# Half block of phase B: eight half tiles for results, w_out operands loaded in halves, and two more rows of g behind the stores

## The chip, the cores and the metric

One core of one Trainium2 chip runs the kernel. The metric is the time of one execution in microseconds (us). The kernel before took 1459.52 us (median of 3 runs, 1458.57 to 1460.76).

## The reference

The inputs are q, k, v of 8 x 8 heads of 576 positions and 64 dimensions, and six weight arrays, all float32.

1. Attention within chunks of 64 positions: softmax(q k^T / 8) v, reshaped to x of 4608 tokens x 512.
2. `a = x @ w1; b = x @ w2; y = (a * b @ w3) @ w_out`, with 512 to 1024 and back to 512.
3. `h = y @ w_in; g = max(h, 0) + alpha * min(h, 0); out = g @ w_out`, with 512 to 2048 and back to 512.

The change lies in step 3.

## The kernel before, in words

The tokens stand in 9 groups of 512. Every large product is made with fp32r operands, each split into a high and a low part, so that one product is three matmuls (lines 812, 813 and 816). The two products of step 3 use a Winograd form of 2 x 2 blocks: seven products j = 0 to 6 stand for eight. Each hidden product has 2 x 3 matmuls, each output product as well.

Phase B (step 3) has two parts. The **hidden part** makes g. It runs over `BLOCKS` = 5 blocks n; blocks 0 to 3 hold two groups of tokens, and the last, the **half block** (`n == LAST`), holds one group, cut into two halves of 256 columns. In each block it runs over 8 steps i in pairs (0,1), (2,3), (4,5), (6,7). TensorE takes, for j = 0 to 6, product j of both steps of the pair (14 products, 84 matmuls a pair). The other engines turn them into four results q of each step, in the order q = 0, 3, 1, 2, so there are 8 results a pair and 32 in the half block. The **output part** makes out = g @ w_out. Its row m = 8g + i takes the g of group g and step i: 7 products, 42 matmuls with 256 columns.

What a result passes through:

- DVE sums products into a tile `gt` (L1690: `u2`, `v`, `c22`, `c12`, `c21`).
- ACT's `parts` (L1366, L1367) writes the positive part into a tile `pos` and the negative part into `gt`. There are `POS` = 4 tiles `pos`, of 128 x 512 each; result k takes tile k mod 4, and in the half block it fills only 256 of the 512 columns. Before it writes, ACT waits until the store of result k - 4 has landed.
- DVE's `prelu` (L1733) adds -alpha times the negative part to `pos`.
- SP's `store_g` (L507) stores `pos` in `g_dram`, or `g_half` for the half block.
- ACT's `keep_p1` (L1349) of the next pair copies product 0 out of its bank; it waits for the `prelu` of q = 2 of the pair before, and TensorE's product j = 3 of the next pair waits for it.

What is made ready for the output part during the half block:

- `load_wo2(i)` (L1374, on ACT's DMA queue) loads the operand of w_out for step i, 1792 KB, from `wo_dram`. It goes into the place of the hidden weights of step i, so it waits for that step's last product. Two loads are issued together after `keep_p1` of the next pair; those of steps 6 and 7 after the last `parts`.
- `load_g(m)` (L540, on SP's queue) loads row m of g. It waits for a free one of 4 places (row m - 4 split by `g_lo`). `G_BEHIND` tells behind which stores of the half block rows 0 to 3 are loaded; the rest follow after all stores of the half block.
- For each row GpSimd makes four sums (`g_sums`, L788 to L793), ACT the high parts (`g_hi`, L1387) and DVE the low parts (`g_lo`, L1458). Rows 0 and 1 are made ready within the pairs (4,5) and (6,7), the others after the last result.

Every engine works in the order in which its instructions are written. SP's queue and ACT's queue feed the same 16 DMA engines.

Of the kernel before, what the change touches and what calls it, by code (L numbers as in the profile page):

```python
# [16 lines left out]
def attention_bilinear_prelu(  # L17
# [54 lines left out]
    G_BEHIND = {1: 0, 3: 1, 5: 2, 7: 3}  # L72
# [33 lines left out]
    with ExitStack() as ctx:  # L106
# [126 lines left out]
        xop_hi = [sem(f"xop_hi{j}") for j in range(OPS)]  # L233
        xop_lo = [sem(f"xop_lo{j}") for j in range(OPS)]
# [31 lines left out]
        yop_hi = [sem(f"yop_hi{j}") for j in range(OPS)]  # L266
        yop_lo = [sem(f"yop_lo{j}") for j in range(OPS)]
# [14 lines left out]
        g_stored = [sem(f"g_stored{i}") for i in range(POS)]  # L282
        alpha_negated = sem("alpha_negated")
# [52 lines left out]
        def operand(n, j):  # L336
            place = {B11: 0, T2: 2, T1: 1, B21: 1, T3: 0, B22: 2 if n == 0 else 0, T4: 1}[j]
            if n < LAST:
                return yop[j], yb[place][:, :, :]
            place, side = {B11: (0, 0), T2: (1, 0), T1: (0, HALF), B21: (2, 0), T3: (0, 0), B22: (2, HALF), T4: (2, 0)}[j]  # L340
            return yop_half[j], yb[place][:, :, side:side + HALF]

# [35 lines left out]
        def _(sp):  # L378
# [23 lines left out]
            def load_wab(f):  # L402
                if f == 4:
                    sp.wait_ge(xop_lo[T2], 1)
# [47 lines left out]
            def load_y(n, q):  # L452

                if n == LAST:
                    if q in (1, 3):
                        return
                    place = q
                else:
                    place = (0, 1, 1, 2)[q]
                if n == 0:  # L460
                    sp.wait_ge(prod_done[6], A_STEPS)
                    sp.wait_ge(w3o_lo_ready, FA)
                    sp.wait_ge(wo_stored[0], 16 * WO_FIRST)
                    if q == 2:
                        sp.wait_ge(yop_lo[T1], 1)
                        sp.wait_ge(t2_made, 1)
                elif q == 2 and n < LAST:
                    sp.wait_ge(yop_lo[T1], n + 1)
                    sp.wait_ge(t2_made, n + 1)
                elif place == 0:  # L470
                    sp.wait_ge(yop_lo[B22], n)
                    sp.wait_ge(yop_lo[T3], n)
                elif place == 1:
                    sp.wait_ge(yop_lo[T4], n)
                else:
                    sp.wait_ge(yop_lo[T2], n)
                    sp.wait_ge(t3_made, n)
                    sp.wait_ge(t4_made, n)
                if n == 1:
                    sp.wait_ge(wop_lo, STEPS)  # L480
                t, h = q % 2, q // 2
                sp.wait_ge(y_stored[t], 16 * (n + 1))
                sp.dma_start(yb[place][:, :, :], y_dram[2 * n + t][:, 2 * h:2 * h + 2, :]).then_inc(yb_loaded[place], 16)

            def load_b22(n):

                sp.wait_ge(yop_lo[T3], n + 1)
                sp.dma_start(yb[0][:, :, :], y_dram[2 * n + 1][:, 2:4, :]).then_inc(yb_loaded[0], 16)

            def load_w(i):  # L490
                if i >= 2:
                    sp.wait_ge(wop_lo, i - 1)
                elif i == 0:
                    sp.wait_ge(yop_lo[T3], 1)
                    sp.wait_ge(yop_lo[B11], 1)
                else:
                    sp.wait_ge(yop_lo[T2], 1)
                    sp.wait_ge(t3_made, 1)
                    sp.wait_ge(t4_made, 1)
                sp.dma_start(w_raw[i % 2][:, 0, :], w_in_out[i][:, 0:TOK]).then_inc(w_raw_loaded[i % 2], 16)  # L500
                sp.dma_start(w_raw[i % 2][:, 1, :], w_in_out[i + STEPS][:, 0:TOK]).then_inc(w_raw_loaded[i % 2], 16)

            def store_g(n, i, q):
                k = result(n, i - i % 2, i, q)
                dst = g_dram[n, i] if n < LAST else g_half[i]
                sp.wait_ge(g_made, k + 1)
                sp.dma_start(dst[:, q, :], pos[k % POS][:, 0:width(n)]).then_inc(g_stored[k % POS], 16)  # L507
# [17 lines left out]
            def load_g(m):  # L525

                g, i = divmod(m, STEPS)
                n, t = divmod(g, 2)
                if m < 4:
                    sp.wait_ge(prod_done[(3, 6, 4, 5)[m]], A_STEPS + STEPS * LAST)  # L530
                else:
                    sp.wait_ge(g_lo_ready, m - G_SLOTS + 1)
                for q in ((t, 2 + t) if n < LAST else range(4)):
                    k = result(n, i - i % 2, i, q)
                    sp.wait_ge(g_stored[k % POS], 16 * (k // POS + 1))
# [116 lines left out]
        def _(pool):  # L652
# [15 lines left out]
            def wab_sums(f):  # L668
                pool.wait_ge(wab_loaded[raw_set(f)], 16 * (f // 2 + 1 if f < 4 else f - 1))
                if f == 4:  # L670
                    pool.wait_ge(xop_lo[B22], 1)
# [6 lines left out]
            def x_t3(b):  # L678
                b11, _, _, _, t2 = x_blocks(b)
                pool.wait_ge(xt2_made, b + 1)  # L680
                pool.wait_ge(xop_lo[B11], b + 1)
                nc.gpsimd.tensor_tensor(b11, t2, b11, ALU.subtract).then_inc(xt3_made, 1)

            def x_t4(b):
                _, _, b21, _, t2 = x_blocks(b)
                pool.wait_ge(xt2_made, b + 1)
                pool.wait_ge(xop_lo[B21], b + 1)
# [33 lines left out]
            def early_sums(n):  # L721
# [10 lines left out]
                if n == 0:  # L732
                    pool.wait_ge(yop_lo[B22], 1)
                if n == LAST:
                    pool.wait_ge(yop_lo[T4], n)
                nc.gpsimd.tensor_tensor(t2, b22, b12, ALU.subtract).then_inc(t2_made, 1)

            def late_sums(n):
# [5 lines left out]
                pool.wait_ge(yop_lo[B11], n + 1)  # L744
                nc.gpsimd.tensor_tensor(b11, t2, b11, ALU.subtract).then_inc(t3_made, 1)
                pool.wait_ge(yop_lo[B21], n + 1)
                nc.gpsimd.tensor_tensor(b21, b21, t2, ALU.subtract).then_inc(t4_made, 1)

            def weight_sums(i):
# [4 lines left out]
                else:  # L754
                    pool.wait_ge(yop_lo[T4], 1)
# [54 lines left out]
        def _(pe):  # L810
# [70 lines left out]
            def a_product(s, j):  # L881
# [3 lines left out]
                if f == 0:  # L885
                    pe.wait_ge(xop_lo[j], n + 1)
# [77 lines left out]
            def hidden_product(n, i, j):  # L964
# [4 lines left out]
                if i == 0:  # L969
                    pe.wait_ge(yop_lo[j], n + 1)  # L970
# [32 lines left out]
            def output(g, i):  # L1003
                m = STEPS * g + i
                if g == 0:
                    pe.wait_ge(wo2_loaded[i], 16)
# [42 lines left out]
        def _(act):  # L1049
# [25 lines left out]
            def keep_x(n):  # L1075
                b, q = x_block(n // 2)
                act.wait_ge(heads_ready, n + 1)
                if b:

                    act.wait_ge(xop_lo[(T3, T1, T4, B22)[q]], b)  # L1080
# [9 lines left out]
            def x_hi(b, j):  # L1090
# [34 lines left out]
                nc.scalar.copy(dst[:, HI, :, :], src).then_inc(xop_hi[j], 1)  # L1125
# [78 lines left out]
            def ab_hi(m):  # L1204
                act.wait_ge(ab_loaded[m % AB_RAW], 16 * (m // AB_RAW + 1))
                if m == 0:

                    act.wait_ge(xop_lo[T4], BLOCKS)
                    act.wait_ge(xop_lo[B22], BLOCKS)
                    act.wait_ge(xop_lo[T3], BLOCKS)  # L1210
# [71 lines left out]
            def operand_hi(n, j):  # L1282
# [21 lines left out]
                nc.scalar.copy(dst[:, HI, :, :], src).then_inc(yop_hi[j], 1)  # L1304
# [46 lines left out]
            def parts(n, i, q):  # L1351
# [18 lines left out]
            def load_wo2(i):  # L1370
# [3 lines left out]
                act.dma_start(wo2[i][:, :, :, :].bitcast(F32), wo_dram[i]).then_inc(wo2_loaded[i], 16)  # L1374

            def g_hi(m):
                act.wait_ge(g_loaded[m % G_SLOTS], 16 * (m // G_SLOTS + 1))
                if m == 0:
                    for j in (B11, T2, T1, B21, T3, B22, T4):
                        act.wait_ge(yop_lo[j], BLOCKS)  # L1380
# [16 lines left out]
            for n in range(BLOCKS):  # L1397
                for pair in range(0, STEPS, 2):
# [39 lines left out]
            def out_copy(g):  # L1438
                act.wait_ge(prod_done[0], A_STEPS + STEPS * BLOCKS + g + 1)
                if g == 0:  # L1440
                    act.wait_ge(g_stored[1], 16 * (4 * STEPS * BLOCKS // POS))
# [14 lines left out]
        def _(dve):  # L1456
# [39 lines left out]
            def x_lo(b, j):  # L1496
                dst, src = x_operand(b, j)
                dve.wait_ge(xop_hi[j], b + 1)
                subtract(dst[:, LO, :, :], src, dst[:, HI, :, :]).then_inc(xop_lo[j], 1)
# [6 lines left out]
            def x_t2(b):  # L1506
# [3 lines left out]
                if b:  # L1510
                    dve.wait_ge(xop_lo[T2], b)
# [147 lines left out]
            def operand_lo(n, j):  # L1659
                dst, src = operand(n, j)  # L1660
                dve.wait_ge(yop_hi[j], n + 1)
                subtract(dst[:, LO, :, :], src, dst[:, HI, :, :]).then_inc(yop_lo[j], 1)
# [59 lines left out]
            def prelu(n, i, q):  # L1722
# [9 lines left out]
                one = pos[k % POS][:, 0:width(n)]  # L1732
# [15 lines left out]
            def out_sums(g):  # L1748
# [3 lines left out]
                if g == 0:  # L1752
                    for slot_of in range(POS):
                        dve.wait_ge(g_stored[slot_of], 16 * (4 * STEPS * BLOCKS // POS))
# [105 lines left out]
```

## Time and profile before

| | before |
|---|---|
| median of the runs | 1459.52 us |
| the profiled execution's own time | 1460.53 us |
| its span | 1458.7 us |
| mean granted TensorE clock | 0.984 |
| TensorE busy | 95% of the span |
| hidden part of the half block, first to last matmul | about 1012 to 1078 us |

The slices of the profile are 36.5 us long; the half block and the first rows of the output part lie in slices 29 to 31 of the 40 (1021 to 1131 us). An idle time in square brackets is that of the engine just before the instruction, with what ended it.

### The profile page before, as it was taken

What the parts mean: (1) busy time and instruction counts of PE and PEld (TensorE: products, weight loads), DVE (VectorE), ACT (ScalarE), POOL (GpSimd) and SP (SyncE); (2) the same over time, 40 slices, a digit from 0 to 9 for tenths busy, and PEclk for the clock granted to TensorE, in tenths of its full rate; (3) what the DMA queues carried; (4) which work ended last, traced back from release to release, by engine and by line L of the source; (5) the groups of instructions that cost most, each with busy time, mean ns of one, the idle gap of its engine ahead of it and who ended that gap; (6) DMA issues with size and microseconds to landing.
All of it is one profiled execution on the core that took longest, in us unless ns stands there. A gap on an engine that the chain in (4) does not pass through costs nothing.

```text
span 1458.7 us, 25062 instructions
## 1 busy us (share of the span) xinstructions
PE 1387.8 (95%) x9888; PEld 1209.8 (83%) x9888; DVE 950.0 (65%) x1300; ACT 624.5 (43%) x1132; POOL 507.9 (35%) x512
## 2 busy tenths in 40 slices
PE   7889999999999999999999999999778999999998
PEld 5668878788788887778876888888778999999998
DVE  6777766765745644354468687877565777776774
ACT  5654432423321244344466565655443343334332
POOL 2233322321312133244563110200118666666652
PEclk9999999999999999999999999999898999999999
DMA  7565655555445789664245444433784344433431
GB/s 274 189 231 184 244 188 181 189 181 195 146 159 194 237 280 371 266 229 167 91 126 173 159 145 156 140 135 111 257 310 162 130 133 139 134 131 131 137 133 50
DMA packets 98885, 262.22 MB, mean 180 GB/s; under 512 B 9936, under 2 KB 16080, under 8 KB 93008
## 3 DMA queue, kind: packets, MB, share of 16 engines
q1 hardware_dynamic: 94016, 207.14, 41.1%
q10 hardware_dynamic: 4752, 53.48, 10.4%
q8 instruction: 78, 1.28, 0.4%
q14 instruction: 39, 0.32, 0.1%
HBM read 160.96 MB, written 99.61 MB: 179 GB/s over the span
## 4 chain that ended last, share of the span: by engine, by line
PE 69%; DVE 8%; DMA 8%; issue 3%; POOL 2%; ACT 2%; SPq 1%; DVEq 0%; ACTq 0%; POOLq 0%
PE bank L812 23%; PE bank L816 22%; PE bank L813 22%; DMA wo_raw<-w_in_out 2%; DMA g_half<-pos 2%; DVE pos L1733 2%; DMA ab_raw<-ab_dram 1%; DVE xop L1458 1%; DMA ab_dram<-ga_w 1%; PE bank L855 1%; DMA g_raw<-g_dram 1%; PE bank L841 1%; PE bank L830 1%; DVE wo_made L1458 1%; DVE gt L1690 1%
## 5 line engine op out<-in xcount | busy, mean ns | idle before, releaser
L812 PE MATMUL bank<-wo,g_hl 128*128 128x256 f32 x1008 | 287.4, 285 | 8.2 <-DVE g_hl L1458 8.1
L813 PE MATMUL bank<-wo,g_hl 128*128 128x256 f32 x1008 | 286.9, 285 | 0.0
L816 PE MATMUL bank<-wo,g_hl 128*128 128x256 f32 x1008 | 286.7, 284 | 0.0
L812 PEld LDWEIGHTS bank<-wo,g_hl 128*128 128x128 f32 x1008 | 195.1, 194 | 9.0 <-issue 8.6
L816 PEld LDWEIGHTS bank<-wo,g_hl 128*128 128x128 f32 x1008 | 195.2, 194 | 0.0
L813 PEld LDWEIGHTS bank<-wo,g_hl 128*128 128x128 f32 x1008 | 195.2, 194 | 0.0
L1458 DVE TENSOR_TENSOR g_hl<-g_raw,g_hl 128x256 fp32r<-128x256 f32 (+1 forms) x144 | 123.1, 894 | 108.8 <-ACT g_hl L1387 108.8
L812 PE MATMUL bank<-yop,wop 128*128 128x512 f32 x448 | 175.4, 391 | 4.6 <-ACT gt L1349 2.0
L1690 DVE TENSOR_TENSOR gt<-bank,gt 128x512 f32<-128x512 f32 (+1 forms) x200 | 122.7, 633 | 80.3 <-PE bank L816 75.4
L813 PE MATMUL bank<-yop,wop 128*128 128x512 f32 x448 | 174.4, 389 | 0.0
L816 PE MATMUL bank<-yop,wop 128*128 128x512 f32 x448 | 174.4, 389 | 0.0
L1387 ACT CAST g_hl<-g_raw 128x256 fp32r<-128x256 f32 (+1 forms) x144 | 66.8, 511 | 219.6 <-issue 180.9
L1733 DVE SCALAR_TENSOR_TENSOR pos<-gt,minus_alpha,pos 128x512 f32<-128x512 f32 (+1 forms) x160 | 125.8, 817 | 35.0 <-ACT gt L1367 33.9
L816 PE MATMUL bank<-ab_hl,w3o 128*128 128x512 f32 x288 | 112.9, 392 | 3.8 <-DVE ab_hl L1458 3.7
L812 PE MATMUL bank<-ab_hl,w3o 128*128 128x512 f32 x288 | 112.3, 390 | 1.8 <-ACT ab_hl L1217 1.8
L813 PE MATMUL bank<-ab_hl,w3o 128*128 128x512 f32 x288 | 112.1, 389 | 0.0
L695 POOL TENSOR_TENSOR ga_w<-ga_w,ga_v 128x512 f32<-128x512 f32 (+1 forms) x40 | 50.9, 1271 | 172.8 <-DVE ga_v L1585 172.8
L1366 ACT ACTIVATE pos<-gt 128x512 f32<-128x512 f32 (+1 forms) x120 | 70.0, 583 | 86.5 <-DMA g_dram<-pos 37.7
L812 PEld LDWEIGHTS bank<-yop,wop 128*128 128x128 f32 x448 | 84.1, 188 | 25.7 <-ACT gt L1349 3.3
L788 POOL TENSOR_TENSOR g_sum<-g_raw 128x256 f32<-128x256 f32 x70 | 56.0, 799 | 138.3 <-DVE g_hl L1458 97.5
L1458 DVE TENSOR_TENSOR ab_hl<-ab_raw,ab_hl 128x512 fp32r<-128x512 f32 x72 | 59.8, 860 | 63.1 <-ACT ab_hl L1217 62.9
L812 PE MATMUL bank<-xop,wab_ring 128*128 128x512 f32 x224 | 90.3, 403 | 9.2 <-DVE ga_u L1595 9.2
(164 smaller groups left out, 3106.0 us busy)
## 6 DMA issues: line engine op xcount, KB each, us to landing
g_dram<-pos SPq DMA_DIRECT2D x128, 256.0 KB, 2.6
g_raw<-g_dram SPq DMA_DIRECT2D x64, 512.0 KB, 4.2
wab_ring<-wab_dram ACTq DMA_DIRECT2D x16, 1792.0 KB, 8.8
qk<-qkv SPq DMA_DIRECT2D x36, 512.0 KB, 5.4
ab_raw<-ab_dram SPq DMA_DIRECT2D x72, 256.0 KB, 4.4
wo_dram<-wo_made SPq DMA_DIRECT2D x8, 1792.0 KB, 8.3
wo<-wo_dram ACTq DMA_DIRECT2D x8, 1792.0 KB, 10.9
yb<-y_dram SPq DMA_DIRECT2D x21, 512.0 KB, 5.3
```

The lines of the kernel that those rows point to most:

```text
L695: nc.gpsimd.tensor_tensor(w, w, ga_v[s % 2][:, 0:width(n)], ALU.mult).then_inc(ab2_made, 1)
L788: nc.gpsimd.tensor_tensor(dst[:, 0, :], a21, a22, ALU.add).then_inc(g_summed, 1)
L812: nc.tensor.matmul(dst, stat(HI), mov(HI), start=first, stop=False, skip_group_check=onto)
L813: nc.tensor.matmul(dst, stat(LO), mov(HI), start=False, stop=False, skip_group_check=onto)
L816: return nc.tensor.matmul(dst, stat(HI), mov(LO), start=False, stop=last, skip_group_check=onto)
L830: mm = nc.tensor.matmul(bank[BANK_S[h]][D * o:D * o + D, D * (CP * i + j):D * (CP * i + j) + D], qk[i][dims, 0, chunk], qk[i][dims, 1, chu ...
L841: mm = nc.tensor.transpose(bank[BANK_S[i]][:, P * j:P * j + P], probs[:, P * j:P * j + P], ident[:, :])
L1366: nc.scalar.activation(pos[k % POS][:, 0:width(n)], src, ACT.Relu)
L1387: last = nc.scalar.copy(dst[:, HI], src)
L1458: return nc.vector.tensor_tensor(dst, whole, hi.bitcast(F32), ALU.subtract)
L1690: return nc.vector.tensor_tensor(tile(n, i, dst), bank[BANKS_XYZ[i % 2][k]][:, 0:width(n)], tile(n, i, src), ALU.add)
L1733: nc.vector.scalar_tensor_tensor(out=one, in0=tile(n, i, q), scalar=minus_alpha[:, f:f + 1], in1=one, op0=ALU.mult, op1=ALU.add).then_inc( ...
```

## The change

- `POS` stays at 4 tiles, but in the half block each holds two results: of the 32, results 0 to 3 use the left halves, 4 to 7 the right ones, and so on. A result thus waits for the store of result k - 8; the first eight wait only for the last full store of their tile. Each half has a semaphore of its own (`half_stored`, 8 of them). Later waits for all stores wait for the eight.
- `load_wo2(i)` becomes `load_wo2(i, e)`, with e the high or the low half of the operand (896 KB). In a pair they are issued at four places: the first after `keep_p1`, the others after `parts` of q = 0, 3 and 1. The last four (steps 6 and 7) follow `g_hi` of rows 2, 3, 4 and 5, one after each. TensorE waits for both halves.
- `G_BEHIND` gets two more entries: row 4 of g is loaded after the stores of q = 0 of the last pair, row 5 after those of q = 1 of the last pair. The loop after the half block starts at row 6.
- To have semaphores for this, those of the operands of x and y (`xop_hi`, `yop_hi` and so on) become one set (`op_hi`, `op_lo`); y's waits count from 5 on.

```diff
-    G_BEHIND = {1: 0, 3: 1, 5: 2, 7: 3}
+    G_BEHIND = {1: 0, 3: 1, 5: 2, 7: 3, 12: 4, 14: 5}
...
+        FULL_RESULTS = 4 * STEPS * LAST
+
+        def pos_tile(n, k):
+            side = HALF * ((k - FULL_RESULTS) // POS % 2) if n == LAST else 0
+            return pos[k % POS][:, side:side + width(n)]
+
+        def result_stored(n, k):
+
+            if n < LAST:
+                return g_stored[k % POS], 16 * (k // POS + 1)
+            return half_stored[k % (2 * POS)], 16 * ((k - FULL_RESULTS) // (2 * POS) + 1)
...
-            for m in range(4, STEPS * GROUPS):
+            for m in range(6, STEPS * GROUPS):
...
-                if k >= POS:
-                    act.wait_ge(g_stored[k % POS], 16 * (k // POS))
-                nc.scalar.activation(pos[k % POS][:, 0:width(n)], src, ACT.Relu)
+                if n == LAST and k - FULL_RESULTS >= 2 * POS:
+                    act.wait_ge(*result_stored(n, k - 2 * POS))
+                elif n == LAST:
+                    act.wait_ge(g_stored[k % POS], 16 * (FULL_RESULTS // POS))
+                elif k >= POS:
+                    act.wait_ge(*result_stored(n, k - POS))
+                nc.scalar.activation(pos_tile(n, k), src, ACT.Relu)
...
-                act.dma_start(wo2[i][:, :, :, :].bitcast(F32), wo_dram[i]).then_inc(wo2_loaded[i], 16)
+                act.dma_start(wo2[i][:, e].bitcast(F32), wo_dram[i][:, e]).then_inc(wo2_loaded[i], 16)
...
                     if n == LAST and pair:
-                        load_wo2(pair - 2)
-                        load_wo2(pair - 1)
+                        load_wo2(pair - 2, HI)
                     if n == LAST and pair == 4:
                         g_hi(0)
...
                     parts(n, b, 0)
...
+                    if n == LAST and pair:
+                        load_wo2(pair - 2, LO)
                     if n == LAST and pair == 6:
                         g_hi(1)
                     parts(n, a, 3)
                     parts(n, b, 3)
+                    if n == LAST and pair:
+                        load_wo2(pair - 1, HI)
...
                     parts(n, a, 1)
                     parts(n, b, 1)
+                    if n == LAST and pair:
+                        load_wo2(pair - 1, LO)
...
-            load_wo2(STEPS - 2)
-            load_wo2(STEPS - 1)
             for m in range(2, STEPS * GROUPS):
                 g_hi(m)
+                if m < 6:
+                    load_wo2(STEPS - 2 + (m - 2) // 2, m % 2)
...
-                one = pos[k % POS][:, 0:width(n)]
+                one = pos_tile(n, k)
```

## Rows read from the trace of the kernel before

**Rows 1.** The page: busy time by engine, and lines of the 40 slices.
```profile
PE 1387.8 (95%) x9888; PEld 1209.8 (83%) x9888; DVE 950.0 (65%) x1300; ACT 624.5 (43%) x1132; POOL 507.9 (35%) x512
PE   7889999999999999999999999999778999999998
PEclk9999999999999999999999999999898999999999
```
**Rows 2.** Windows: TensorE's busy time first, then PEclk, DMA share, GB/s at the end.
```profile
1023.36:1040.85 17.49, 17.49 (x144) 17.29 (x144) 13.23 (x32) 9.32 (x27) 2.98 (x4) 1.00 0.70 241
1052.55:1057.86 5.31, 5.31 (x25) 5.31 (x26) 1.91 (x5) 3.92 (x10) 0.00 (x0) 0.50 0.93 298
1108.11:1112.47 4.36, 4.36 (x20) 4.36 (x21) 3.52 (x3) 1.80 (x3) 4.20 (x5) 0.50 0.39 124
1120.00:1180.00 60.00, 59.90 (x498) 59.57 (x497) 45.07 (x51) 23.52 (x38) 42.82 (x51) 1.00 0.41 135
```
**Rows 3.** Timeline of PE: the first matmul after each gap from 1023 to 1109 us.
```profile
1042.80 0.38 PE L812 MATMUL bank<-yop_half,wop 128*128 128x256 f32 x1 [1.95 <-DVE gt L1690]
1052.55 0.58 PE L812 MATMUL bank<-yop_half,wop 128*128 128x256 f32 x1 [5.38 <-ACT gt L1349]
1063.18 0.39 PE L812 MATMUL bank<-yop_half,wop 128*128 128x256 f32 x1 [0.86 <-DVE gt L1690]
1070.41 0.39 PE L812 MATMUL bank<-yop_half,wop 128*128 128x256 f32 x1 [4.10 <-ACT gt L1349]
1083.60 0.36 PE L812 MATMUL bank<-wo,g_hl 128*128 128x256 f32 x1 [0.63 <-DVE g_hl L1458]
1090.67 0.36 PE L812 MATMUL bank<-wo,g_hl 128*128 128x256 f32 x1 [1.81 <-DVE g_hl L1458]
1108.11 0.55 PE L812 MATMUL bank<-wo,g_hl 128*128 128x256 f32 x1 [5.64 <-DVE g_hl L1458]
```
**Rows 4.** The chain that ended last: start us, us, what.
```profile
1037.72 11.04 DMA g_half<-pos
...
1056.54 0.21 PE bank L816
...
1076.26 7.66 DMA g_half<-pos
...
1087.55 12.04 DMA g_raw<-g_dram
```
**Rows 5.** Line L507, 1050 to 1052 us: stores with no load in flight, issue to landing.
```profile
DMA to landing us min/median/max: 1.7/1.8/1.9
```
**Rows 6.** DMA view of 1089 to 1095 us: queue, packets, MB, share of 16 engines.
```profile
q10 hardware_dynamic: 179, 2.34, 93.7%
q1 hardware_dynamic: 178, 0.17, 7.9%
```
**Rows 7.** Timeline of ACT: the first two loads, and parts after a long wait.
```profile
1032.89 0.84 ACTq L1374 DMA_DIRECT2D wo<-wo_dram  x2
...
1067.43 0.42 ACT L1366 ACTIVATE pos<-gt 128x256 f32<-128x256 f32 x1 [8.20 <-DMA g_half<-pos]
```
**Rows 8.** Timeline of DVE: low parts of row 0, of row 1, then four prelu.
```profile
1059.85 1.02 DVE L1458 TENSOR_TENSOR g_hl<-g_raw,g_hl 128x256 fp32r<-128x256 f32 x2
1060.78 1.22 DVE L1458 TENSOR_TENSOR g_hl<-gt,g_hl 128x1024 fp32r<-128x1024 f32 x1
...
1079.64 2.14 DVE L1458 TENSOR_TENSOR g_hl<-g_raw,g_hl 128x256 fp32r<-128x256 f32 x2
1081.69 1.76 DVE L1458 TENSOR_TENSOR g_hl<-gt,g_hl 128x1024 fp32r<-128x1024 f32 x1
...
1084.76 2.33 DVE L1733 SCALAR_TENSOR_TENSOR pos<-gt,minus_alpha,pos 128x256 f32<-128x256 f32 x4 [1.31 <-ACT gt L1367]
```
**Rows 9.** Line L1374, 1085 to 1086 us: loads of steps 6 and 7.
```profile
L1374 ACTq DMA_DIRECT2D wo<-wo_dram x2: 347/358/368, 1085.2 to 1085.7; - x2
DMA to landing us min/median/max: 7.5/9.7/11.9
```

More of the change, by code:

```diff
@@ L232, in attention_bilinear_prelu @@
         xt4_made = sem("xt4_made")
-        xop_hi = [sem(f"xop_hi{j}") for j in range(OPS)]
-        xop_lo = [sem(f"xop_lo{j}") for j in range(OPS)]
+        op_hi = [sem(f"op_hi{j}") for j in range(OPS)]
+        op_lo = [sem(f"op_lo{j}") for j in range(OPS)]
         w_hi_ready = sem("w_hi_ready")
@@ L282, in attention_bilinear_prelu @@
         g_stored = [sem(f"g_stored{i}") for i in range(POS)]
+        half_stored = [sem(f"half_stored{i}") for i in range(2 * POS)]
         alpha_negated = sem("alpha_negated")
@@ L403, in load_wab @@
                 if f == 4:
-                    sp.wait_ge(xop_lo[T2], 1)
+                    sp.wait_ge(op_lo[T2], 1)
                     sp.wait_ge(xt3_made, 1)
@@ L464, in load_y @@
                     if q == 2:
-                        sp.wait_ge(yop_lo[T1], 1)
+                        sp.wait_ge(op_lo[T1], BLOCKS + 1)
                         sp.wait_ge(t2_made, 1)
                 elif q == 2 and n < LAST:
-                    sp.wait_ge(yop_lo[T1], n + 1)
+                    sp.wait_ge(op_lo[T1], BLOCKS + n + 1)
                     sp.wait_ge(t2_made, n + 1)
                 elif place == 0:
-                    sp.wait_ge(yop_lo[B22], n)
-                    sp.wait_ge(yop_lo[T3], n)
+                    sp.wait_ge(op_lo[B22], BLOCKS + n)
+                    sp.wait_ge(op_lo[T3], BLOCKS + n)
                 elif place == 1:
-                    sp.wait_ge(yop_lo[T4], n)
+                    sp.wait_ge(op_lo[T4], BLOCKS + n)
                 else:
-                    sp.wait_ge(yop_lo[T2], n)
+                    sp.wait_ge(op_lo[T2], BLOCKS + n)
                     sp.wait_ge(t3_made, n)
@@ L493, in load_w @@
                 elif i == 0:
-                    sp.wait_ge(yop_lo[T3], 1)
-                    sp.wait_ge(yop_lo[B11], 1)
+                    sp.wait_ge(op_lo[T3], BLOCKS + 1)
+                    sp.wait_ge(op_lo[B11], BLOCKS + 1)
                 else:
-                    sp.wait_ge(yop_lo[T2], 1)
+                    sp.wait_ge(op_lo[T2], BLOCKS + 1)
                     sp.wait_ge(t3_made, 1)
@@ L670, in wab_sums @@
                 if f == 4:
-                    pool.wait_ge(xop_lo[B22], 1)
+                    pool.wait_ge(op_lo[B22], 1)
                     pool.wait_ge(xt2_made, 1)
@@ L732, in early_sums @@
                 if n == 0:
-                    pool.wait_ge(yop_lo[B22], 1)
+                    pool.wait_ge(op_lo[B22], BLOCKS + 1)
                 if n == LAST:
-                    pool.wait_ge(yop_lo[T4], n)
+                    pool.wait_ge(op_lo[T4], BLOCKS + n)
                 nc.gpsimd.tensor_tensor(t2, b22, b12, ALU.subtract).then_inc(t2_made, 1)
@@ L754, in weight_sums @@
                 else:
-                    pool.wait_ge(yop_lo[T4], 1)
+                    pool.wait_ge(op_lo[T4], BLOCKS + 1)
                     pool.wait_ge(t4_made, 1)
@@ L885, in a_product @@
                 if f == 0:
-                    pe.wait_ge(xop_lo[j], n + 1)
+                    pe.wait_ge(op_lo[j], n + 1)
                 if j == 0:
@@ L1005, in output @@
                 if g == 0:
-                    pe.wait_ge(wo2_loaded[i], 16)
+                    pe.wait_ge(wo2_loaded[i], 32)
                 pe.wait_ge(g_lo_ready, m + 1)
@@ L1206, in ab_hi @@
                 if m == 0:
-                    act.wait_ge(xop_lo[T4], BLOCKS)
-                    act.wait_ge(xop_lo[B22], BLOCKS)
-                    act.wait_ge(xop_lo[T3], BLOCKS)
+                    act.wait_ge(op_lo[T4], BLOCKS)
+                    act.wait_ge(op_lo[B22], BLOCKS)
+                    act.wait_ge(op_lo[T3], BLOCKS)
                 if m >= AB_HL:
@@ L1440, in out_copy @@
                 if g == 0:
-                    act.wait_ge(g_stored[1], 16 * (4 * STEPS * BLOCKS // POS))
+                    act.wait_ge(half_stored[1], ALL_HALF)
+                    act.wait_ge(half_stored[1 + POS], ALL_HALF)
                 else:
@@ L1497, in x_lo @@
                 dst, src = x_operand(b, j)
-                dve.wait_ge(xop_hi[j], b + 1)
-                subtract(dst[:, LO, :, :], src, dst[:, HI, :, :]).then_inc(xop_lo[j], 1)
+                dve.wait_ge(op_hi[j], b + 1)
+                subtract(dst[:, LO, :, :], src, dst[:, HI, :, :]).then_inc(op_lo[j], 1)
             def x_t1(b):
@@ L1510, in x_t2 @@
                 if b:
-                    dve.wait_ge(xop_lo[T2], b)
+                    dve.wait_ge(op_lo[T2], b)
                     dve.wait_ge(xt3_made, b)
@@ L1660, in operand_lo @@
                 dst, src = operand(n, j)
-                dve.wait_ge(yop_hi[j], n + 1)
-                subtract(dst[:, LO, :, :], src, dst[:, HI, :, :]).then_inc(yop_lo[j], 1)
+                dve.wait_ge(op_hi[j], BLOCKS + n + 1)
+                subtract(dst[:, LO, :, :], src, dst[:, HI, :, :]).then_inc(op_lo[j], 1)
             def wo_lo(i):
@@ L1752, in out_sums @@
                 if g == 0:
-                    for slot_of in range(POS):
-                        dve.wait_ge(g_stored[slot_of], 16 * (4 * STEPS * BLOCKS // POS))
+                    for slot_of in range(2 * POS):
+                        dve.wait_ge(half_stored[slot_of], ALL_HALF)
                 out_add(g, 0, w, 1, u)
```

29 lines of the change are left out of this document (14 added, 15 removed).

## The prediction, made before the change ran

> **What bounds the kernel now.** I read the page first, then windows, TensorE's timeline, the chain of waits, the DMA view, and last the timelines of ACT and DVE. The page says that TensorE is busy 95% of the span and that its row falls to 7 and its granted clock to 8 only in slices 29 to 31 [rows 1]. Everything after 1112 us is TensorE at full speed: 59.90 of 60.00 us busy, clock 1.00, 0.12 us a matmul (60 us by 502, the count of each undisturbed 60 us window; the row shown has 498) [rows 2]. So the end moves with the time at which the output part gets going.
>
> TensorE's timeline gives seven gaps between 1023.36 and 1108.11 us: 1.95 + 5.38 + 0.86 + 4.10 + 0.63 + 1.81 + 5.64 = 20.37 us [rows 3]. In these 84.75 us it has 468 matmuls to do: 300 hidden ones (336 less the 36 of the first three products) and 4 rows of 42. At 0.12 us that is 56.0 us (468 x 0.1197). Gaps and work make 76.4 us, so 8.4 us go to slow matmuls. Four windows at clock 0.50 (1.2 GHz) follow the gaps, and one of them is shown [rows 2]; they hold 15.1 us of matmuls at 0.21 us [rows 4], of which (1 - 0.12/0.213) = 0.44 is loss, 6.6 us. The rest is the longer first matmul after each gap (0.36 to 0.58 us [rows 3]). After 1108.11 another 4.36 us run at 0.50 [rows 2], a loss of 1.9 us. All that this stage could give back is 20.4 + 8.4 + 1.9 = 30.7 us.
>
> Who makes the gaps: the chain shows stores of results in flight for 11.04 and 7.66 us, and row 4 of g for 12.04 us [rows 4]; the same stores take 1.8 us when no load of w_out is in flight [rows 5]. ACT's `parts` waits up to 8.20 us for such a store [rows 7], `prelu` waits for it, then `keep_p1`, then product 3 of the next pair: the gaps of 5.38 and 4.10 us, ended by ACT L1349. The gap of 1.95 us is a DVE sum in line behind a held `prelu`. The gap of 5.64 us is row 4 of g, issued only behind all stores.
>
> Why the stores are slow: while the loads of steps 6 and 7 run, q10 (ACT's queue) passes 179 packets and q1 (SP's) 178 [rows 6]. The engines take one packet from each in turn. q10 uses 93.7% of 16 x 6 us = 90 us for 2.34 MB, so 38.4 engine-us a MB; q1's packets of 1 KB take 7.6 us / 178 = 0.043 us. A load of 1.84 MB is 8 packets an engine and 4.4 us, a store of 8 small packets 0.34 us alone, but behind loads each of its packets waits for a large one.
>
> The Trainium skill (DMA: Bandwidth & Descriptors, "Queues, rings and completion order") says that an engine drains a whole packet of some 9 to 17 descriptors from one ring before it turns to another. Against the 179 to 178 of [rows 6] the trace speaks for single turns; what the rule would make of the sum is below.
>
> **Part 1, half tiles.** Adds nothing on the path: eight waits in place of four ahead of the first sums of the output part, on stores long landed by then. Each result now waits for the same result of the pair before, so a store has about 7 us from issue until it is missed instead of about 2. First pair: nothing waits any more, and nothing is gained, as TensorE runs through there (144 matmuls in 17.49 us [rows 2]). At 1040.85 the gap of 1.95 us goes, as the results of q = 3 wait only for stores of the first pair, landed by then. Product 3 of the third pair (after 144 + 24 matmuls) is reached at 1023.36 + 168 x 0.12 = 1043.5 us; `prelu` of the second pair is through at about 1042, so the 5.38 us go too.
>
> **Part 2, loads in halves.** A half is 0.92 MB, 35.2 engine-us, 2.2 us, with packets of half the size. A store in turn with one half takes 2.2 + 0.34 = 2.5 us, a row of g (16 packets of 2 KB, 0.08 us each, 1.3 us alone) goes in turn with two halves, 5.7 us. Eight more issues cost ACT 8 x 0.36 = 2.9 us [rows 9], 0.7 us in each pair; ACT has room in every pair except where it waits.
>
> What must pass from 1034 us (first load issued at 1032.89 [rows 7]; the packets start some 1.1 us later): row 1 of g with halves 1 and 2, to 1039.7. Then the stores of the second pair. The first three go with three halves, to 1047.2; by then ACT itself is held for a moment and q10 runs dry, so store 4 and a third of row 2 pass quickly, the rest of row 2 with two more halves, to about 1053; then store 5, at 1053.4. ACT wants store 5 (q = 1) at 1049. By the same counting, row 1 and two whole loads should have been through at 1034 + 8.8 + 1.3 = 1044.1 before, and the store behind them landed at 1048.76 [rows 4], which is 4.7 us late, 1.5 of it the usual landing. With half the packets in flight I take 2 us on top of 1053.4, so 1055.5, between 1054 and 1058. From that `parts` to TensorE's product 3 it took 1070.41 - 1067.43 = 3.0 us [rows 3, 7], plus one issue of 0.36: 1058.9. TensorE would be there at 1043.5 + 48 x 0.12 (rest of the third pair) + 36 x 0.12 (start of the fourth) = 1053.6, and 1054.6 with the DVE gap below. **One stall of 4.3 us stays**, between 0 and 7 us, and with it one window of low clock, 3.4 us x 0.44 = 1.5 us (0 to 3).
>
> The gap of 0.86 us is not touched: it is the 2.2 us of `g_lo(0)` on DVE ahead of the sum that product 1 waits for [rows 8]. It stays, 1.1 us with the slow first matmul.
>
> The Trainium skill (same page, "Bandwidth" and "Anatomy of one DMA") asks for DMAs of 1 MiB and more, with 2.0 us fixed for each. That speaks against halves of 0.9 MB: 16 of them one after another would take 16 x 4.1 = 66 us, to about 1100 us, when step 7 is wanted at about 1101, so the sum would grow by 0 to 3 us. In [rows 9] two loads issued 0.5 us apart land 4.9 us apart for 4.4 us of packets, so most of a fixed part hides behind the load in flight.
>
> **Part 3, rows 4 and 5 earlier.** Product 3 of the last pair at 1058.9, 48 matmuls and 1.5 us of low clock: the output part begins at T = 1066.2. Row 4 goes out when the first results of the last pair are stored, about 1062, in turn with at most two halves, so it lands before 1074, is summed and split (3.5 + 2 + 3.9 us) by 1083.5, and is wanted at T + 20 = 1086. The gap of 5.64 us goes, and so does the low clock behind it. SP puts the last two stores behind row 5, whose wait (`g_lo(1)`) is over before the results ahead of it are made, so it holds nothing. The halves of steps 6 and 7 are issued by T + 16 and wanted at T + 30 and T + 35; loads took at most 11.9 us [rows 9].
>
> Rows 1 to 3 have little air. DVE has from the end of the last pair on: a sum to T + 0.4, `g_lo(1)` at 3.9 us, four `prelu` at 2.33, `g_lo(2)` at 3.9 [rows 8]: T + 10.5, wanted at T + 10.0. I take 1.0 us for this in place of 0.63 + 1.81 (0 to 4 with a low clock).
>
> **The sum.** Left of the 30.7 us: 1.1 + 4.3 + 1.5 + 0.3 (slow first matmul) + 1.0 = 8.2. Gain 22.5 us. The profiled execution took 1460.53 us (span 1458.7, 1.8 around it), 1.0 above the median of 1459.52. 1460.5 - 22.5 = 1438.0; against the median, **1437.0 us**. Nothing else changes: the renamed semaphores wait for the same events.
>
> **Rivals.**
>
> - A, the stores no longer hold anybody (q10 runs dry more often than counted, or q1 gets more than a turn for a turn). Only the DVE gap and the 1.0 us stay: gain 28.6, 1430.9. For it: ACT throttles q10 itself as soon as it waits. By the Trainium skill's rule of whole packets each row of g would pass in one turn, 3.5 us instead of 5.7; with two rows ahead of store 5 that leaves a stall near 0 and 1431 to 1432.
> - B, the half block is bound by the DMA engines' work, and stalls move on rather than go. From 1034 until the last store that a `parts` waits for (q = 2 of the third pair) there pass 11 halves (24.2 us), 16 stores (5.4) and three rows of g (3.9): 33.5 us, to 1067.5 without any hole, 1070 with the 2 us of landing, against 1062 where TensorE would be without a stall. For it: the share of 0.70 to 0.93 in [rows 2]. If both long gaps (5.38 + 4.10) and their low clock (5.3 and 3.4 us x 0.44 = 3.8) stay, with the 2.1 us of the other terms, 16 us of the 30.7 stay: gain 15, 1444.5; with row 4 late again by half of its gap, 1448.
> - C, slower: the clock. Each wait, however short, could open a window at 0.50, and the new kernel could have many short ones where the old had few long ones. With 7.6 us of idle and ramp left, the clock must cost over 23 us for a loss: 23 / 0.44 = 52 us of low clock between 1043 and 1112, nearly the whole stage. Time then: 1460 to 1465. Against it: the old kernel had 19.5 us of it with 20 us of gaps, and the gap of 0.86 us was followed by none.
> - D, the change does not reach the path, as another wait of the same length is behind each one removed: 1458 to 1461. Against it: the 12.04 us of row 4 are issue order alone.
>
> **How the numbers follow.** Forecast (1433 to 1442) 0.50, A 0.17, B (1442 to 1451) 0.26, C 0.04, D 0.03. Under 0.2% (2.9 us) this kernel's time can't be told from no change. Range: A's end less 1, and B to 1449: 1430 to 1449. Faster 0.93 (forecast, A, B), same 0.03 (D), slower 0.04 (C).
>
> **What would show it.** Right: no gap before product 3 of the third pair; one gap of some 4 us, ended by ACT L1349, before product 3 of the fourth, with ACT L1366 ahead of it waiting for a store; no gap before row 4; the first output matmul near 1066 us; q1's stores in the half block at 2 to 6 us to landing. Wrong: store waits in the third pair already; a gap ended by a load of w_out; or more than two windows at 0.50 after 1043 us.

## The result, and the profile after

The changed kernel took 1441.47 us (median of 4 runs, 1437.92 to 1446.48), the kernel before 1459.05 us in the same comparison. The ratio is 0.9885, with a 95% interval of 0.985 to 0.992: faster by 17.6 us, or 1.2%, with the whole interval below 1. Timed twice more, beside other kernels, it took 1440.43 and 1438.58 us against 1461.35 and 1461.07 (ratios 0.9856 and 0.9854). The forecast was 1437.0, the range 1430 to 1449.

The page of the changed kernel: busy time by engine, and its slices. They answer to [rows 1].

```profile
span 1439.5 us, 25080 instructions
...
PE 1382.7 (96%) x9888; PEld 1205.3 (84%) x9888; DVE 949.5 (66%) x1300; ACT 624.6 (43%) x1132; POOL 513.8 (36%) x512
...
PE   7889999999999999999998999999989999999998
PEclk9999999999999999999999999999999999999999
DMA  7565755546444789855243343444496333444431
```

TensorE's row has lost its 7s in slices 29 and 30, the clock row its 8s, and the DMA row has a 9 in slice 30, in the half block. What that 9 means is what the last experiments ask.

TensorE's timeline of the changed kernel, the first matmul after each gap from product 3 of the first pair on, and the first one of the output part (1068.23, no gap). They answer to [rows 3].

```profile
1053.63 0.38 PE L826 MATMUL bank<-yop_half,wop 128*128 128x256 f32 x1 [0.59 <-ACT gt L1385]
1058.01 0.39 PE L826 MATMUL bank<-yop_half,wop 128*128 128x256 f32 x1 [3.41 <-DVE gt L1715]
1068.23 0.28 PE L826 MATMUL bank<-wo,g_hl 128*128 128x256 f32 x1
1074.06 0.35 PE L826 MATMUL bank<-wo,g_hl 128*128 128x256 f32 x1 [0.64 <-DVE g_hl L1483]
1095.22 0.36 PE L826 MATMUL bank<-wo,g_hl 128*128 128x256 f32 x1 [0.78 <-DVE g_hl L1483]
1112.64 0.39 PE L826 MATMUL bank<-wo,g_hl 128*128 128x256 f32 x1 [0.64 <-DVE out_w L1771]
```

Before there were 20.4 us of gaps up to row 4; now there are 4.6 (0.59 + 3.41 + 0.64), and 1.4 us behind it. One stretch of 3.41 us runs at the lower of the two clock levels, from 1058.44 on, right behind the gap of 3.41 us; before there were 23.9 us of such stretches, idle time inside them included.

So that differences elsewhere in the span don't count, I measure a **stage** on TensorE's timeline: from product 3 of the first pair (300 + 504 matmuls ahead, 96 us at 0.1195) to the first matmul of row 12. (The half block's first matmul stands at 1017.36 us before and at 1019.96 after; the table ahead of the prediction puts it some 5 us too early, at about 1012.) The stage took 127.6 us before and 105.6 us after. That is a gain of 21.9 us, though the span shrank by only 19.2 us: the changed kernel entered the stage at 1026.16 us and not at 1023.36. In its trace a gap of 4.28 us stood at 783 us, at the hand-over between the first two full blocks, which the change doesn't touch. It was absent before, in e1 to e4 and in the two later profiles of the same kernel (e5, e12), and stood again, with 4.29 us, in e6 and e10. Over all profiles of this study the stage began between 1020.2 and 1027.0 us. Single executions of this kernel thus differ by several us ahead of the stage.

### The profile page after: what moved, and what is told of

The parts are those of the page before. It is cut to its first block, busy times and chain, and to the rows that moved or that the text cites. A ratio compares the mean times of both kernels' runs of the same rounds, so it can differ in the third digit from the quotient of the medians.

```text
span 1439.5 us, 25080 instructions
## 1 busy us (share of the span) xinstructions
PE 1382.7 (96%) x9888; PEld 1205.3 (84%) x9888; DVE 949.5 (66%) x1300; ACT 624.6 (43%) x1132; POOL 513.8 (36%) x512
## 3 DMA queue, kind: packets, MB, share of 16 engines
q10 hardware_dynamic: 5904, 53.48, 10.3%
## 4 chain that ended last, share of the span: by engine, by line
PE 69%; DVE 8%; DMA 7%; POOL 4%; issue 2%; ACT 2%; SPq 1%; DVEq 0%; ACTq 0%; POOLq 0%
PE bank L826 23%; PE bank L830 22%; PE bank L827 22%; DMA wo_raw<-w_in_out 2%; DVE pos L1758 2%; DMA ab_raw<-ab_dram 1%; DVE xop L1483 1%; PE bank L869 1%; DMA ab_dram<-ga_w 1%; DMA g_half<-pos 1%; PE bank L855 1%; PE bank L844 1%; DVE wo_made L1483 1%; DMA g_raw<-g_dram 1%; DVE g_hl L1483 1%
## 5 line engine op out<-in xcount | busy, mean ns | idle before, releaser
L826 PEld LDWEIGHTS bank<-yop,wop 128*128 128x128 f32 x448 | 84.8, 189 | 26.4 <-DVE gt L1715 6.5
L1483 DVE TENSOR_TENSOR g_hl<-g_sum,g_hl 128x1024 fp32r<-128x1024 f32 x70 | 101.2, 1446 | 0.0
L830 PEld LDWEIGHTS bank<-yop,wop 128*128 128x128 f32 x448 | 84.7, 189 | 17.7
```

Source lines behind the costliest of these rows:

```text
L826: nc.tensor.matmul(dst, stat(HI), mov(HI), start=first, stop=False, skip_group_check=onto)
L830: return nc.tensor.matmul(dst, stat(HI), mov(LO), start=False, stop=last, skip_group_check=onto)
L1483: return nc.vector.tensor_tensor(dst, whole, hi.bitcast(F32), ALU.subtract)
```

## The experiments

The times, with the stage from each one's profile:

| run | what differs | time, us | before, us | ratio (95%) | stage, us |
|---|---|---|---|---|---|
| before | | | | | 127.6 |
| after | the whole change | 1441.5 | 1459.1 | 0.9885 (0.985 to 0.992) | 105.6 |
| e1 | half tiles + rows | 1444.4 | 1460.4 | 0.9888 (0.9872 to 0.9904) | 110.5 |
| e2 | half tiles alone | 1448.8 | 1460.4 | 0.9917 (0.9898 to 0.9936) | 116.2 |
| e3 | halves alone | 1451.6 | 1460.4 | 0.9945 (0.9926 to 0.9965) | 122.1 |
| e4 | rows alone | 1456.0 | 1460.4 | 0.9964 (0.9947 to 0.9982) | 121.2 |
| e5 | the whole change | 1440.4 | 1461.4 | 0.9856 (0.9825 to 0.9887) | 107.7 |
| e6 | + rows 1 to 3 later | 1436.8 | 1461.4 | 0.9828 (0.9807 to 0.9848) | 107.3 |
| e7 | + low parts later | 1438.5 | 1461.4 | 0.9845 (0.9823 to 0.9866) | 105.9 |
| e8 | + both | 1438.5 | 1461.4 | 0.9839 (0.9818 to 0.9859) | 104.5 |
| e9 | half the load | 1432.5 | 1461.1 | 0.9807 (0.9781 to 0.9832) | 100.3 |
| e10 | more load | 1454.2 | 1461.1 | 0.9946 (0.9931 to 0.9962) | 118.3 |
| e11 | as e1 | 1445.9 | 1461.1 | 0.9899 (0.9873 to 0.9924) | 113.3 |
| e12 | the whole change | 1438.6 | 1461.1 | 0.9854 (0.9827 to 0.9882) | 108.0 |

### The three parts one by one

**e1, the whole change without the halves**

```diff
-                        load_wo2(pair - 2, HI)
+                        load_wo2(pair - 2)
+                        load_wo2(pair - 1)
...
```

and the other places where halves are issued are gone.

> The changed kernel with each load of w_out whole again, two together as before; half tiles and rows 4 and 5 stay. Theory 1 (the engines' work is the limit in this stage: from 1035 to 1090 us they are busy all the time, and stores took 10.1 to 12.1 us with halves as they took 11.0 with whole loads, so halves bring little): 1442 us, between 1439 and 1446. Theory 2 (halves shorten the turns, a store in turn with 8 packets of 0.27 us instead of 0.54): the two gaps ended by ACT L1349's copy come back in part, 1447 to 1452.

The time, 1444.4, lies within what theory 1 said. The trace says what theory 2 said. TensorE's timeline of e1, the first matmul after its two large gaps:

```profile
1048.73 0.58 PE L826 MATMUL bank<-yop_half,wop 128*128 128x256 f32 x1 [4.04 <-ACT gt L1363]
1082.50 0.55 PE L826 MATMUL bank<-wo,g_hl 128*128 128x256 f32 x1 [3.08 <-DVE g_hl L1477]
```

The first is the old gap before product 3 of the third pair, ended by ACT's copy of product 0. The chain of waits of e1 tells which stores held it and the second one:

```profile
1033.26 14.36 DMA g_half<-pos
1062.38 12.97 DMA g_half<-pos
```

The first is the last store of the first pair. In the changed kernel the last two stores of the first pair landed after 7.4 and 7.6 us. So the second pair's results have to wait even with twice the tiles, if the loads are whole. As the time alone left the worth of the halves open, it was measured again, in e11 and e12.

**e2, half tiles alone**

```diff
-    G_BEHIND = {1: 0, 3: 1, 5: 2, 7: 3, 12: 4, 14: 5}
+    G_BEHIND = {1: 0, 3: 1, 5: 2, 7: 3}
```

and the loads whole, as in e1.

> Half tiles alone, loads of w_out whole and row 4 after all stores as before. Theory 1 (distance from store to reuse is what counts): the gap of 1.95 us and most of 5.38 and 4.10 go, with their low clock, and the 5.64 us of row 4 with its low clock stay: 1450 us, between 1446 and 1453. Theory 2 (half tiles need the halves): 1454 to 1458.

1448.8 us, theory 1's time: the largest part, 11.6 us. Its reason holds in part. The gaps of 1.95 and 4.10 us are gone, but of the 5.38 us 4.23 stay, before product 3 of the third pair and again ended by ACT's copy, and 2.47 us stand before row 2. The gap ahead of row 4 stays as expected, in TensorE's timeline of e2:

```profile
1094.98 0.45 PE L826 MATMUL bank<-wo,g_hl 128*128 128x256 f32 x1 [4.98 <-DVE g_hl L1477]
```

Between e2 and e1 this gap and the low clock behind it go, and 4.4 us of the time with them.

**e3, halves alone**

```diff
-            side = HALF * ((k - FULL_RESULTS) // POS % 2) if n == LAST else 0
-            return pos[k % POS][:, side:side + width(n)]
+            return pos[k % POS][:, 0:width(n)]
```

with the waits on four tiles as before, and row 4 after all stores.

> Loads in halves alone; four whole tiles for results and row 4 after all stores as before. Theory 1: a store is still reused after two to three us and lands after 8 to 11, so nothing is gained, 1456 to 1461. Theory 2 (turns are shorter): store waits of 4 to 5 us instead of 7 to 8, 1450 to 1454.

1451.6 us, 8.8 below before. This is theory 2's time, and theory 1, mine, missed. But theory 2's reason is only half borne out. The first matmuls after the two gaps that ACT's copy ends, in TensorE's timeline of e3:

```profile
1048.70 0.58 PE L823 MATMUL bank<-yop_half,wop 128*128 128x256 f32 x1 [5.73 <-ACT gt L1360]
1066.29 0.58 PE L823 MATMUL bank<-yop_half,wop 128*128 128x256 f32 x1 [3.55 <-ACT gt L1360]
```

They are 5.73 and 3.55 us long against 5.38 and 4.10 [rows 3]. What went is the gap of 1.95 us (0.31 left) and 6.8 us of low clock. The profiled execution spans 6.8 us less than that of before: 5.5 in the stage and 1.3 ahead of it. The other 2 of the 8.8 us are not in this profile, whose execution took 1453.7 us against the median of 1451.6.

**e4, rows 4 and 5 alone**

```diff
-    G_BEHIND = {1: 0, 3: 1, 5: 2, 7: 3}
+    G_BEHIND = {1: 0, 3: 1, 5: 2, 7: 3, 12: 4, 14: 5}
```

> Rows 4 and 5 of g behind stores of the last pair alone; four whole tiles and whole loads as before. Theory 1: the gap of 5.64 us before row 4 goes, and the low clock after it (1.9 us): 1452 us, between 1449 and 1455. Theory 2 (the engines' work is full, so that a row loaded earlier holds the last stores, on which four tiles still wait): the gaps before rows 1 and 2 grow by 3 to 5 us, 1455 to 1459.

1456.0 us, 4.4 below before. That is theory 2's time (1455 to 1459), and theory 1, up to 1455, missed by 1 us. The trace, of an execution that took 1453.1 us, the shortest of the five, is nearer to theory 1. No gap stands ahead of row 4 any more, only 0.66 us ahead of row 5, the stage gives back 6.4 us, and the gaps before rows 1 and 2 did not grow by 3 to 5 us (0.63 and 1.92 against 0.63 and 1.81). Something was given back in the hidden part: in the place of 5.38 there are 6.76 us, of 4.10 there are 4.62.

The single parts bring 11.6 + 8.8 + 4.4 = 24.8 us. The whole brings 17.6, 20.9 and 22.5 in its three timings. So they nearly add up, with a few us lost.

### Order against work

**e5, the changed kernel again**

> The changed kernel as it is, beside the next three on the same chip. Both theories: 1441.5 us, between 1438 and 1446, with the one large gap before product 1 of the fourth pair.

1440.4 us, stage 107.7 us, with one large gap, of 3.38 us before product 1 of the fourth pair. Three small ones of 0.64 to 1.04 us stand in the output part.

**e6, rows 1 to 3 later**

```diff
-    G_BEHIND = {1: 0, 3: 1, 5: 2, 7: 3, 12: 4, 14: 5}
+    G_BEHIND = {1: 0, 7: 1, 9: 2, 11: 3, 12: 4, 14: 5}
```

> The changed kernel with rows 1, 2 and 3 of g later on SP's queue: row 1 behind all stores of the second pair, rows 2 and 3 behind q = 3 and q = 2 of the third. Theory 1 (order: the stores of q = 0 of the second pair are late because row 1 stands ahead of them, 256 packets that pass in turn with the halves): these stores land 5 us earlier, the gap of 3.41 us and its low clock go, 1436.5 us, between 1434 and 1439. Theory 2 (work: the engines are full from 1035 us on, whatever the order): another store or row is late instead, 1440 to 1444.

The gap shrank to 1.68 us and the output part began 39.5 us after the start of the stage, against 42.1 in the changed kernel's first profile and 43.7 in e5. Then the gain was given back. TensorE's timeline of e6:

```profile
1053.81 0.39 PE L826 MATMUL bank<-yop_half,wop 128*128 128x256 f32 x1 [1.68 <-DVE gt L1715]
1067.96 0.58 PE L826 MATMUL bank<-wo,g_hl 128*128 128x256 f32 x1 [3.11 <-DVE gt L1715]
1084.22 0.35 PE L826 MATMUL bank<-wo,g_hl 128*128 128x256 f32 x1 [1.70 <-DVE g_hl L1483]
```

The gap of 3.11 us is at product 3 of row 0, behind a store issued at 1049.92 us that took 13.09; the one of 1.70 is ahead of row 3. The stage took 107.3 us as before. The time of 1436.8 is inside theory 1's range, the pattern is theory 2's: another store and another row are late instead. Of the 3.6 us to e5 little can be claimed: the intervals of the ratios overlap, and the profiled execution took 1439.9 us, the longest of its four.

**e7, low parts of row 0 later on DVE**

```diff
                     c12(n, b)
-                    if n == LAST and pair == 4:
-                        g_lo(0)
...
                     c21(n, b)
+                    if n == LAST and pair == 4:
+                        g_lo(0)
```

> The changed kernel with the low parts of row 0 made on DVE after the last sum of the third pair, no longer between two sums. Theory 1 (the gap is store wait plus these 2.1 us, as the sum that product 1 waits for is behind both): the gap of 3.41 us shrinks to 1.3, 1439.5 us, between 1437 and 1442. Theory 2 (the chain then ends in the copy of product 0, which the same store holds): no gain, 1441 to 1443.

1438.5 us. The gap before product 1 shrank to 1.33 us as theory 1 said, with one of 1.13 before product 0. The output part began at 40.6 us; then 1.49 us of gap came at product 3 of row 0 and 1.59 before row 5, and row 12 began at 105.9, no earlier than in the changed kernel's best profile. 2.0 us less than e5 is less than the runs can tell.

**e8, both**

> Both of the last two edits. Theory 1: neither a store nor the low parts hold the fourth pair, and no gap over 0.7 us stays before the output part: 1435.5 us, between 1433 and 1438. Theory 2 (full engines): 1439 to 1443.

1438.5 us. Before the output part only 0.45 and 0.91 us of gaps are left, it begins after 37.9 us, no stretch of the stage runs at the low clock, and yet the stage takes 104.5 us, 8 over TensorE's 96. Seven gaps of 0.45 to 1.01 us stand in it, five of them in rows 0 to 4. The time lies between the two ranges, and its interval overlaps e5's; the profiled execution, with 1435.8 us, was the shortest of its four. Three edits each shrank their gap, and other gaps came, so that the stage gained 0.4 to 3.2 us against e5. That speaks for a limit behind them all, but doesn't show it.

**e9, half the load**

```diff
-                                     lambda e: wo2[i][:, e, (0, 4, 3, 1, 5, 2, 6)[j], :],
+                                     lambda e: wo2[i][:, HI, (0, 4, 3, 1, 5, 2, 6)[j], :],
...
-                    if n == LAST and pair:
-                        load_wo2(pair - 2, LO)
...
-                    if n == LAST and pair:
-                        load_wo2(pair - 1, LO)
...
-                if m < 6:
+                if m in (2, 4):
```

> The changed kernel without the low halves of the w_out operands: 8 loads of 896 KB in place of 16; the matmuls that read a low half read the high one instead, so their count and shape stay and part of the computation is replaced. Theory 1 (the bytes that the 16 engines pass between 1036 and 1090 us are the limit): 17 us less of the engines' time, every store and row lands early, the stage from product 3 of the first pair to the start of row 12 falls from 106 to 108 us to 97 to 100, 1433 us, between 1430 and 1436. Theory 2 (the order on the queues and DVE's chain hold the stage): 103 us or more, 1437 to 1441.

**e10, more load**

```diff
+                if e == LO and i < 6:
+                    act.dma_start(wo_again[i].rearrange("p o c -> p (o c)"), wo_dram[i][:, e].rearrange("p o c -> p (o c)")).then_inc(again, 16)
```

> The changed kernel with six more transfers of 896 KB on ACT's queue, one behind the low half of each of steps 0 to 5, from DRAM to DRAM, that nobody waits for: 13 us more of the engines' time. Theory 1 (bytes are the limit): the stage takes 8 to 14 us more, 1449 to 1456. Theory 2: 0 to 4 us more, 1441 to 1445.

The windows of 1036 to 1090 us decide: TensorE's busy time first, at the end PEclk, the DMA engines' share, and GB/s. The changed kernel:

```profile
1036.00:1090.00 54.00, 49.36 (x395) 48.78 (x395) 34.12 (x67) 26.96 (x68) 21.25 (x25) 0.97 1.03 400
```

e9:

```profile
1036.00:1090.00 54.00, 52.51 (x436) 52.13 (x435) 42.82 (x73) 30.46 (x72) 32.86 (x34) 1.00 0.82 278
```

e10:

```profile
1036.00:1090.00 54.00, 43.64 (x321) 42.65 (x320) 32.67 (x65) 24.93 (x64) 12.73 (x16) 0.87 1.03 409
```

The 16 engines are full in the changed kernel (share 1.03, 400 GB/s) and in e10; in e9 they are not. TensorE gets through 395 matmuls in these 54 us, 436 with half the load and 321 with more. e9 took 1432.5 us with a stage of 100.3, e10 1454.2 with 118.3. Both times are what theory 1 wrote down, and far from theory 2; e9's stage is 0.3 us over theory 1's 97 to 100. Against e12, timed beside them, they are 6.1 us below and 15.6 above. Of the 17.1 us between the spans of e10 and e12, 10.3 lie in the stage and 6.8 ahead of it, where e10's profile has the gap of 4.29 us in the full blocks. In e9 the gap of 3.4 us before product 1 shrank to 0.85, and with 0.64 before row 1 that is all, 1.5 us, though neither DVE's order nor the order on SP's queue was touched. **The amount of load that passes between 1036 and 1090 us is a limit of the changed stage.** This is shown by taking load away and by adding it, not only argued from the share. Two things are left. The edits change the bytes together with ACT's issues; but the six added issues took 3.2 us of ACT in all (0.48 to 0.71 us each), which is not enough for the 10.3 us of stage. And it is not the whole account of the time: e11, below, moves the same bytes.

### What the halves are worth

**e11 and e12, whole loads against the changed kernel, side by side**

> Half tiles and rows 4 and 5 with whole loads once more, beside the changed kernel itself in the next run. If halves bring what the pages show (4.04 us before product 3 of the third pair and 3.08 before row 2, against 3.4 us before product 1 of the fourth): 1444 us, 2 to 5 above the next run. If they bring nothing: within 1.5 us of it.

> The changed kernel itself, for the comparison with the run before it: 1441 us, between 1438 and 1444.

1445.9 us (1445.11 to 1447.53) against 1438.6 (1437.65 to 1443.08): the halves are worth 7.3 us beside half tiles and rows, more than I had expected. In the stage it is 113.3 against 108.0 us. The gap before product 3 of the third pair is back in e11 with 4.23 us, as in e1 (4.04) and e2 (4.23): beside half tiles, whole loads are its cause, seen three times.

The same windows as above, 1036 to 1090 us, first e11 and then e12:

```profile
1036.00:1090.00 54.00, 45.23 (x328) 44.48 (x328) 34.78 (x65) 25.77 (x65) 17.19 (x23) 0.87 1.00 383
```

```profile
1036.00:1090.00 54.00, 49.24 (x380) 48.29 (x379) 36.02 (x66) 25.99 (x64) 20.62 (x25) 0.94 1.00 383
```

The engines are equally full and pass 383 GB/s in both, and TensorE gets through 328 matmuls against 380. So full engines alone don't set the end: with the same bytes, the way in which they are cut and issued is worth 7.3 us more.

## Why the prediction was right, and where its steps were not

The time fell inside the range, and direction and size were forecast: 22.5 us by the sum, against 17.6, 20.9 and 22.5 us in the three timings. The stage gave back 21.9 us in the first profile, 19.9 and 19.6 in those of e5 and e12. Part of the agreement is luck, as the steps show:

- **Gaps of 1.95 and 5.38 us go**: they did, in all three profiles of the changed kernel. I gave this to the half tiles alone. For the 5.38 us that was wrong: with half tiles and whole loads 4.04 to 4.23 us stay (e1, e2, e11), with halves alone 5.73 (e3). It takes both.
- **One stall of 4.3 us before product 3 of the fourth pair, behind the store of q = 1**: there was one stall, of 3.41 + 0.59 us, but at products 0 and 1 and behind the stores of q = 0. ACT's two waits for them, in its timeline of the changed kernel:

```profile
1050.41 0.38 ACT L1384 ACTIVATE pos<-bank 128x256 f32<-128x256 f32 x1 [2.88 <-DMA g_half<-pos]
1052.91 0.38 ACT L1384 ACTIVATE pos<-bank 128x256 f32<-128x256 f32 x1 [1.84 <-DMA g_half<-pos]
```

  The chain on DVE, in the timeline of the changed kernel, which answers to [rows 8]:

```profile
1053.61 0.48 DVE L1758 SCALAR_TENSOR_TENSOR pos<-gt,minus_alpha,pos 128x256 f32<-128x256 f32 x1 [2.02 <-ACT gt L1385]
...
1054.68 1.02 DVE L1483 TENSOR_TENSOR g_hl<-g_raw,g_hl 128x256 fp32r<-128x256 f32 x2
1055.61 1.22 DVE L1483 TENSOR_TENSOR g_hl<-gt,g_hl 128x1024 fp32r<-128x1024 f32 x1
1056.75 0.87 DVE L1758 SCALAR_TENSOR_TENSOR pos<-gt,minus_alpha,pos 128x256 f32<-128x256 f32 x2
1057.54 0.75 DVE L1715 TENSOR_TENSOR gt<-bank,gt 128x256 f32<-128x256 f32 x2
```

  `prelu` of q = 0 waits for ACT, ACT for the store; the low parts of row 0 and two more results follow, then the sum that ends TensorE's gap. The step that failed is the count of what had to pass first. I let row 1 of g start with the first half. Ahead of it stood some three stores of the first pair: from the first packets of the first half at 1036.5 us to 1040.5 SP's queue passed 466 packets and ACT's 139, and row 1's own packets of 2 KB begin only at about 1040. The trace of before had such packets too, and I left them out. Row 1 landed at 1047.8 us and not at 1039.7; 2.8 of these 8.1 us are the later start of the stage. Line L554, 1035 to 1036 us, row 1 of g, and line L521, 1040 to 1043 us, the first stores of the second pair, in the changed kernel:

```profile
L554 SPq DMA_DIRECT2D g_raw<-g_dram x1: 530/530/530, 1035.7 to 1035.7; - x1
DMA to landing us min/median/max: 12.2/12.2/12.2
```

  and the stores:

```profile
L521 SPq DMA_DIRECT2D g_half<-pos x4: 320/324/399, 1040.2 to 1042.6; - x4
DMA to landing us min/median/max: 10.1/11.2/11.7
```

  The statement that stores would take 2 to 6 us was wrong: they took up to 12.1, no less than in [rows 4]. What changed is that they now may. The start of the output part still came out near, 42.1 us after the start of the stage against 42.8 predicted (43.7 in e5, 44.3 in e12), because the earlier and slightly shorter stall lay in the same pair. That the stall had nearly the size forecast for another store at another product is luck.
- **The DVE gap of 0.86 us stays**: it did not stand alone, but its 2.2 us of low parts lay inside the gap of 3.41, as e7 shows.
- **One window of low clock**: one, of 3.41 us, in the first profile; 6.83 us at gaps of the same length in e5 and e12, and there another 3.41 us at the start of the stage.
- **The gap before row 4 goes**: yes; a smaller one of 0.78 us came before row 5 (in e12 0.79 before row 4).
- **1.0 us for rows 1 to 3**: 0.64, before row 1.
- **Packets of the two queues take turns one by one**: borne out with halves too. The DMA view of 1044 to 1050 us of the changed kernel (queue, packets, MB, share of 16 engines), which answers to [rows 6]:

```profile
q10 hardware_dynamic: 345, 2.17, 86.3%
q1 hardware_dynamic: 345, 0.33, 15.7%
```

  345 to 345, with packets of 7 KB against 1 KB. Equal counts alone would also fit turns of eight packets each; the starts of the packets settle it. In these 6 us there are 393 pairs of a 1 KB packet and a 7 KB packet that starts 41 to 51 ns after it (a 1 KB packet takes 46 ns), where other spacings have about 140; pairs of two 1 KB packets at that spacing number 132, as at any other. The whole packets of 9 to 17 descriptors in the Trainium skill (DMA: Bandwidth & Descriptors, "Queues, rings and completion order") are not what these rows show, and its result, 1431 to 1432 us, did not come. Neither did the loss from DMAs under 1 MiB (same page, "Bandwidth", measured on transfers issued from GpSimd, while these are issued from ACT): here 896 KB against 1792 KB gained 7.3 us.
- **Rivals**: A (no store holds anybody) was wrong. B had the right mechanism, full engines, and the wrong price: it took both long gaps to stay (its terms also add up to 15.4 us and not 16). I gave it 0.26. It counted 33.5 us of work from 1034 us, where TensorE would be there after 28, and I still put the forecast on the order of the transfers. C and D did not occur.

## What to carry to other kernels

Where transfers of one queue hold back another, count everything that the engines pass from the moment in which both are busy, including what was issued just before. With the engines full, moving one row or one sum moved the wait and brought little (e6 to e8, 2 to 4 us that the runs can hardly tell), taking load away brought 6.1 us. How the same bytes are cut and issued still counted, 7.3 us (e11, e12). Twice the buffers make a late store harmless without making it earlier, and that alone was the largest part here. When several edits each remove their gap and the end hardly moves, halve the load and add to it: two runs tell what a timeline of gaps can't. And keep a run with the same load in another order, as a full engine alone proves nothing.

## What the hardware showed that I had not expected

- With the engines full, issuing itself became slow. Line L521, 1041 to 1046 us, of the changed kernel: duration of the issue in ns, least, median, most.

```profile
L521 SPq DMA_DIRECT2D g_half<-pos x7: 320/429/2160, 1041.1 to 1045.7; - x7
DMA to landing us min/median/max: 10.9/11.6/12.1
```

  The first four stores of the half block took 0.32 to 0.40 us to issue; here it was up to 2.16, and SP stood still meanwhile.
- Cutting a large transfer in two and issuing the halves 3.5 us apart let through the two stores right behind the first one: they landed after 7.4 and 7.6 us, where in e1, beside two whole loads issued 0.4 us apart, they took 10.3 and 14.4. It did not speed up small transfers in general: the eight stores of the second pair took 10.1 to 12.1 us in the changed kernel and 3.9 to 10.6 in e1.
